# A linear-attention and MoE kernel: state products on four quarters of the array, the own term on the score diagonal, a rewritten prologue and routing

## The edit

- `mix_state` runs both halves of a pair interleaved, and the two heads of the second half put their result into each other's 64 columns of the array (`i ^ h`), so that four products with 64 rows and 64 columns use four different quarters. `to_rows` has a second form that puts the heads back.
- From the second pair on, the own term is no longer a product of `own_v` with the identity. GpSimd writes it on the diagonal of `score` (with zeros elsewhere), and `mask` copies the scores of earlier tokens over it with a predicated copy instead of multiplying with `later`.
- The expert choice of a batch is made inside the loop; only the last batch's is left for after it. The routing's matrices are bfloat16, the prefix over experts is one scan over all, the list is summed in PSUM and copied before the slot table is made, and ScalarE makes one of the `high_parts`.
- The first tiles are split into high and low parts straight from PSUM; six chunks of weights are loaded early instead of four; later tiles are flipped one step later.
- In the prologue the embeddings are handled first, `ident` is made first, the first keys are loaded from ScalarE's queue, and GpSimd's work for the first pairs is reordered. TensorE gets products without use (`START_WARM`, `NEXT_WARM`, `stay_warm`).

```diff
...
+    START_WARM, NEXT_WARM, LIST_WARM, TILE_WARM = 36, 10, 28, 4
...
-            def own_values(n):
+            def own_values():
+
+                pool.wait_ge(own_sum, 1)
+                pool.wait_ge(v_in[0], 32)
+                pool.tensor_tensor(out=own_v[:, :, :, 0:D], in0=vals[:, 0, :, :, 0:D],
+                                   in1=own[:, 0].unsqueeze(3).broadcast_to([P, CH, 2, D]), op=ALU.mult
+                                   ).then_inc(own_ready, 1)
+
+            def own_diagonal(n):
+
                 pool.wait_ge(own_sum, n + 1)
-                pool.wait_ge(v_in[n % RING], 32 * (n // RING + 1))
                 if n >= 2:
                     pool.wait_ge(mixed, 2 * (n - 1))
-                pool.tensor_tensor(out=own_v[:, n % 2, :, :, 0:D], in0=vals[:, n % RING, :, :, 0:D],
-                                   in1=own[:, n % 2].unsqueeze(3).broadcast_to([P, CH, 2, D]), op=ALU.mult
-                                   ).then_inc(own_v_ready, 1)
+                pool.affine_select(
+                    out=score[:, n % 2].rearrange("q c i t -> q (c i) t"),
+                    in_=own[:, n % 2].rearrange("q c i -> q (c i)").unsqueeze(2).broadcast_to([P, CH * 2, P]),
+                    compare_op=ALU.is_equal, fill=0.0, base=0, pattern=[[0, CH * 2], [-1, P]],
+                    channel_multiplier=1).then_inc(own_ready, 1)
             pool.wait_ge(suffix_ok, 2)
-            for n in range(2):
-                own_products(n)
-                own_times_u(n)
-            own_values(0)
+            own_products(0)
+            own_times_u(0)
+            own_products(1)
+            own_values()
+            own_times_u(1)
             for n in range(ALL - 1):
                 if n + 2 < ALL:
                     pool.wait_ge(suffix_ok, n + 2)
                     own_products(n + 2)
                     own_times_u(n + 2)
-                own_values(n + 1)
+                own_diagonal(n + 1)
...
+            act.dma_start(emb_in[:, :], emb).then_inc(small_in, 16)
+            act.dma_start(tau_col[:, :], tau.rearrange("(a b) -> a b", a=1).broadcast_to([P, 1])).then_inc(small_in, 16)
+            for i in range(2):
+                act.dma_start(raw["k"][:, 0, :, i, 0:D], k[0, i].rearrange("(c q) d -> q c d", q=P)
+                              ).then_inc(raw_in["k"][0], 16)
+            act.wait_ge(warm_ok, 1)
+            act.activation(squares[:, 0:1], ones[0:E, 0:1], ACT.Sqrt).then_inc(act_seq, 1)
+            act.wait_ge(small_in, 32)
+            act.wait_ge(act_seq, 1)
+            act.activation(squares[:, :], emb_in[:, :], ACT.Square, accum_out=emb_s[:, 0:1]).then_inc(emb_sq, 1)
+            act.wait_ge(emb_sq, 2)
+            act.activation(emb_s[:, 2:3], emb_s[:, 1:2], ACT.Sqrt).then_inc(emb_root, 1)
             take(0, "w")
...
-            act.wait_ge(hot_ready, 1)
-            for c in range(EARLY):
+            act.wait_ge(own_ready, ALL)
+            act.wait_ge(hot_kept, 1)
+            for c in range(3):
+                high_chunk(0, c)
+            act.wait_ge(placed, 1)
+            act.wait_ge(iotas, 6)
+            act.activation(high_parts[:, :, 0, :], high_hot[:, :, :], ACT.Copy, scale=tok_low[:, 0:1]
+                           ).then_inc(numbered, 1)
+            for c in range(3, EARLY):
                 high_chunk(0, c)
...
+            def first_x(t):
+
+                width = min(P, SLOT - P * t)
+                src = bank[t % 2][:, 0:DM].rearrange("q (c t) -> q c t", c=KD)
+                act.wait_ge(x_flipped, t + 1)
+                act.copy(xh[:, :, P * t:P * t + width], src[:, :, 0:width]).then_inc(xh_ok, 1)
+
             for t in range(reach(0)):
+                first_x(t)
                 square_tile(t)
...
             def embeddings():
-
+                dve.wait_ge(small_in, 32)
+                dve.wait_ge(emb_sq, 1)
+                dve.tensor_scalar(emb_s[:, 1:2], emb_s[:, 0:1], TINY, None, ALU.max).then_inc(emb_sq, 1)
...
+            def rows_matrix():
+                dve.wait_ge(consts, 1)
                 dve.wait_ge(emb_turned, 1)
+                for x in range(2):
+                    for i in range(2):
+                        rows = slice(64 * (i ^ x), 64 * (i ^ x) + D)
+                        mark(dve.tensor_copy(to_rows[rows, x, :, D * i:D * (i + 1)],
+                                             ident[rows, rows].unsqueeze(1).broadcast_to([D, PAIRS, D])))
+                settle()
                 for i in range(2):
...
@@ -954,10 +997,11 @@
                 s = 2 * n + h
                 dve.wait_ge(scored, s + 1)
                 if n:
-                    dve.wait_ge(mixed, s - 1)
+                    dve.wait_ge(own_ready, n + 1)
                 for i in range(2):
-                    dve.tensor_tensor(score[:, h, i].rearrange("q c t -> q (c t)"), bank[2 + i][:, 0:HALF * P],
-                                      later[:, :, :].rearrange("q c t -> q (c t)"), ALU.mult).then_inc(masked, 1)
+                    dve.copy_predicated(score[:, n % 2, HALF * h:HALF * (h + 1), i],
+                                        later[:, :, :].bitcast(I32),
+                                        bank[2 + i][:, 0:HALF * P].rearrange("q (c t) -> q c t", c=HALF)).then_inc(masked, 1)
...
+            def largest_of(b, after):
+                rows = slice(CH * b, CH * (b + 1))
+                dve.wait_ge(dots_ok, b + 1)
+                after(dve.tensor_reduce(out=best[:, :], in_=dots[:, rows, :], axis=AX, op=ALU.max))
+                after(dve.tensor_tensor(maxed[:, :, :], dots[:, rows, :],
+                                        best[:, :].unsqueeze(2).broadcast_to([P, CH, E]), ALU.is_equal))
+
+            def first_of(b, after):
+
+                rows = slice(CH * b, CH * (b + 1))
+                after(dve.tensor_tensor(maxed[:, :, :], maxed[:, :, :],
+                                        expert_no[:, :].unsqueeze(1).broadcast_to([P, CH, E]), ALU.mult))
+                after(dve.tensor_reduce(out=lead[:, :], in_=maxed[:, :, :], axis=AX, op=ALU.min))
+                dve.tensor_tensor(hot[:, :, rows], lead[:, :].unsqueeze(1).broadcast_to([P, E, CH]),
+                                  expert_no[:, :].unsqueeze(2).broadcast_to([P, E, CH]), ALU.is_equal
+                                  ).then_inc(hot_ready, 1)
...
+            embeddings()
             suffix_of(0)
             prefix_of(0)
             keys_of(0)
             receptance_of(0)
             suffix_of(1)
-            dve.wait_ge(emb_sq, 1)
-            dve.tensor_scalar(emb_s[:, 1:2], emb_s[:, 0:1], TINY, None, ALU.max).then_inc(emb_sq, 1)
-            own_of(0)
             dve.wait_ge(consts, 4)
             for n in range(ALL):
                 mask(n, 0)
-                if n + 1 < ALL:
+                if n + 1 < ALL and n:
                     own_of(n + 1)
+                if n == 0:
+                    own_of(0)
                 mask(n, 1)
                 if n == 0:
-                    embeddings()
+                    rows_matrix()
+                    own_of(1)
                     dve.tensor_scalar(earlier[:, :], later[:, 0, :], -1.0, None, ALU.add).then_inc(earlier_ok, 1)
                 if n + 1 < ALL:
                     prefix_of(n + 1)
                 carry(n)
+                if n > 1 and n % PAIRS == 0:
+                    add_dots(n // PAIRS - 1)
+                    largest_of(n // PAIRS - 1, after)
+                if n > PAIRS and n % PAIRS == 1:
+                    first_of(n // PAIRS - 1, after)
                 if n + 1 < ALL:
                     keys_of(n + 1)
                     receptance_of(n + 1)
@@ -1017,14 +1084,13 @@
                     judge()
                 if n + 2 < ALL:
                     suffix_of(n + 2)
-                if n and n % PAIRS == 0:
-                    add_dots(n // PAIRS - 1)
-            add_dots(B - 1)
-            dve.wait_ge(own_v_ready, ALL)
-
-
             dve.wait_ge(flag_ok, 1)
             plain = dve.value_load(bad_i[0:1, 0:1], min_val=0, max_val=1)
+            add_dots(B - 1)
+            largest_of(B - 1, after)
+            first_of(B - 1, after)
+            dve.wait_ge(own_ready, ALL)
+            dve.wait_ge(hot_ready, B)
...
+            dve.nop().then_inc(hot_kept, 1)
             settle()
-            dve.wait_ge(dots_ok, B)
-            after(dve.tensor_reduce(out=mx[:, :], in_=dots[:, :, :], axis=AX, op=ALU.max))
-            after(dve.tensor_tensor(t192[1][:, :, :], dots[:, :, :], tokens(mx), ALU.is_equal))
-            after(dve.tensor_tensor(t192[2][:, :, :], t192[1][:, :, :], experts(expert_no), ALU.mult))
-            after(dve.tensor_reduce(out=a[:, :], in_=t192[2][:, :, :], axis=AX, op=ALU.min))
-            dve.tensor_tensor(hot[:, :, :], a[:, :].unsqueeze(1).broadcast_to([P, E, NT]),
-                              expert_no[:, :].unsqueeze(2).broadcast_to([P, E, NT]), ALU.is_equal
-                              ).then_inc(hot_ready, 1)
```

(172 more changed lines are left out.)

156 lines of the change are left out of this document (66 added, 90 removed).

## The computation

```
# r, k, w, v: (4, 8, 768, 48) = batch, head, token, d        state: (4, 8, 48, 48)
for t in range(S):
    cur = (u * k_t) outer v_t                      # the token's own term
    y_t = r_t @ (state + cur)
    state = w_t[:, None] * state + k_t outer v_t
x = y as (3072 tokens, 384)
# MoE, E = 8: expert = argmax of normalised dots / tau; gate = its softmax probability
out[mask] = gate * (relu(x[mask] @ w1[e]) @ w2[e])
# second MLP: max(x @ m1, x @ m2, x @ m3), relu, @ m_out
```

## The kernel as it stood

| | us |
|---|---|
| time, median of 3 (range) | 777.75 (777.35 to 778.68) |
| the profiled execution's own time, its span | 777.89, 776.2 |
| TensorE matmuls busy in the span | 720.7 (93%) |
| DVE, ScalarE, GpSimd busy | 417.3 (54%), 300.7 (39%), 129.0 (17%) |
| granted TensorE clock 20 to 40 us | 0.66 |
| granted TensorE clock 200 to 210, 210 to 220, 220 to 230, 230 to 240 us | 0.62, 0.50, 0.50, 0.67 |
| granted TensorE clock in 40 to 200 and 240 to 500 us | 1.00 |

### Its profile

The page is one execution under the profiler, slowest core; times in us unless marked ns, Lnnn a source line. Parts: engine busy times, 40 slices in busy tenths (PEclk is TensorE's granted clock), DMA queues, the critical chain, the costliest instruction groups (busy, mean ns, idle before and its releaser), DMA issues.

```text
span 776.2 us, 13361 instructions
## 1 busy us (share of the span) xinstructions
PE 720.7 (93%) x5026; PEld 648.4 (84%) x5026; DVE 417.3 (54%) x659; ACT 300.7 (39%) x616; POOL 129.0 (17%) x121
## 2 busy tenths in 40 slices
PE   4599999999338999999999999999999999999995
PEld 3598999998228999999999998898898988988885
DVE  6688888887665666565445444423324233243231
ACT  4266666665225556555435544202202022021120
POOL 3534433340134232000000000010020110200102
PEclk9699999999759999999999999999999999999999
DMA  9988878951037575543343340000010000100001
GB/s 143 157 155 141 138 133 135 150 132 33 17 102 238 163 223 162 157 122 106 99 133 110 93 130 0 1 27 15 1 41 1 20 21 1 41 0 11 32 0 41
DMA packets 148683, 66.49 MB, mean 86 GB/s; under 512 B 119560, under 2 KB 146320, under 8 KB 148624
## 3 DMA queue, kind: packets, MB, share of 16 engines
q1 hardware_dynamic: 132752, 51.44, 30.8%
q0 software_dynamic: 3072, 9.54, 3.3%
q10 hardware_dynamic: 12800, 4.72, 2.6%
HBM read 56.14 MB, written 9.54 MB: 85 GB/s over the span
## 4 chain that ended last, share of the span: by engine, by line
PE 90%; DVE 3%; issue 3%; DMA 1%; POOL 1%; SPq 1%; ACT 1%; DVEq 0%; POOLq 0%; ACTq 0%
PE bank L1319 22%; PE bank L1321 22%; PE bank L1320 22%; PE bank L1347 4%; PE bank L1360 3%; PE bank L1425 3%; PE bank L1400 3%; PE bank L1405 3%; PE bank L1415 3%; PE bank L1380 2%; PE bank L1370 1%; DMA x_got<-x_tokens,slot_tok 1%; PE bank L1485 1%; DVE low_hot L1140 1%; POOL rku L560 0%
## 5 line engine op out<-in xcount | busy, mean ns | idle before, releaser
L1319 PE MATMUL bank<-bh,mh 128*128 128x512 f32 x324 | 127.4, 393 | 0.0
L1321 PE MATMUL bank<-bh,ml 128*128 128x512 f32 x324 | 126.7, 391 | 0.0
L1320 PE MATMUL bank<-bl,mh 128*128 128x512 f32 x324 | 125.7, 388 | 0.0
L623 POOL DMA_INDIRECT out_dram<-o_put,slot_tok x24 | 25.2, 1052 | 440.3 <-DVE o_put L1289 440.3
L1298 DVE TENSOR_TENSOR g<-bank,g 128x512 f32<-128x512 f32 x36 | 24.9, 692 | 122.6 <-ACT g L847 122.6
L1240 DVE SCALAR_TENSOR_TENSOR hl<-bank,hh 128x432 fp32r<-128x432 f32 x64 | 38.9, 607 | 77.6 <-ACT hh L802 73.2
L1319 PE MATMUL bank<-xh,w1h 128*128 128x432 f32 x192 | 71.8, 374 | 2.2 <-DVE xl L1193 2.2
L1321 PEld LDWEIGHTS bank<-bh,ml 128*128 128x128 f32 x324 | 60.6, 187 | 14.3
L1320 PEld LDWEIGHTS bank<-bl,mh 128*128 128x128 f32 x324 | 60.8, 188 | 13.1
L1319 PEld LDWEIGHTS bank<-bh,mh 128*128 128x128 f32 x324 | 60.9, 188 | 12.4
L847 ACT COPY g<-bank 128x512 f32<-128x512 f32 x36 | 21.1, 587 | 126.9 <-PE bank L1321 126.9
(11 more groups left out here) (191 smaller groups left out, 1395.3 us busy)
## 6 DMA issues: line engine op xcount, KB each, us to landing
w_raw<-in_moe_w_dram SPq DMA_DIRECT2D x79, 384.0 KB
raw_w<-in_w_dram SPq DMA_DIRECT2D x32, 144.0 KB, 4.1
raw_k<-in_k_dram SPq DMA_DIRECT2D x32, 144.0 KB, 4.4
raw_r<-in_r_dram SPq DMA_DIRECT2D x32, 144.0 KB, 4.5
vals<-in_v_dram SPq DMA_DIRECT2D x32, 144.0 KB, 3.4
x_tokens<-x_rows ACTq DMA_DIRECT2D x32, 144.0 KB, 3.8
w_raw<-in_moe_w_out_dram SPq DMA_DIRECT2D x3, 384.0 KB
x_got<-x_tokens,slot_tok POOLq DMA_INDIRECT x24
```

The source lines that it names most:

```text
L623: pool.indirect_dma_start(out=out, out_offset=bass.IndirectOffsetOnAxis(ap=slot_tok[:, n:n + 1], axis=0), in_=o_put[:, n % SB, :], in_offs ...
L1319: pe.matmul(dst, sh, mh_, start=first, stop=False)
L1320: pe.matmul(dst, sh, ml_, start=False, stop=False)
L1321: return pe.matmul(dst, sl_, mh_, start=False, stop=last)
```

## Measured

Faster: a run takes 1.3% less time than it did.

The changed kernel takes 767.34 us (median of 4, 765.55 to 769.48), the kernel before 777.55 us: a ratio of 0.9869, 95% interval 0.984 to 0.9898. It is faster by 10.2 us, where 25.8 us were forecast, and the time lies 3.3 us above the range.

A forecast was written before the change was run, and what follows sets the result against it. The prediction took DVE to become the loop's limit instead of TensorE, the rest staying TensorE-bound. Loop, prologue and routing savings gave 777.75 - 9 - 5 - 11.5, about 752 us, range 742 to 764 us.

The forecast's parts named there:

- GpSimd, busy 3.13 us of a pair's 10.63, has room: Loop over pairs: GpSimd, busy 3.13 us a pair, was said to have room.
- where it should have been -9: Loop over pairs: 0.65 us less per pair, over 15 pairs about 9 us less.
- DVE would set the pace, with 9.9 to 10.0 us per pair: Loop: TensorE needs some 8.8 us; DVE's 9.12, half a microsecond of mask wait and expert choice give 9.9 to 10.0.
- the expert choice in the loop costs about 0.3 us a pair: Loop over pairs: expert choice moved into the loop adds about 0.3 us to DVE's time per pair.
- the four quarters shorten a pair by up to 0.6 us while TensorE is the limit: State products in the loop, 14.4 us for 11 pairs: shrink by up to 0.6 us a pair if four quarters overlap.
- the predicated copy costs what the multiplication does: Mask in the loop: the predicated copy was taken to cost the multiplication's 553 ns.
- The rival that would have made the kernel slower, twice the price: Masks: copy at twice 553 ns, four add 2.2 us a pair, 24 us in all, about 785 us; slower: chance 0.05.
- Prologue, 5 us: Prologue, before ending with the second pair's scores at 39.21 us: should save about 5 us.
- the two reasons given: Prologue: earlier embeddings and the mask no longer waiting for the own sum, together about 5 us.
- Routing, 11.5 us: Routing to expert products: gather about 6.5 us earlier; direct splitting, earlier weights, full TensorE clock about 5 us more.

## Review

### Why the prediction was wrong

The main cause of the missing 15 us is a collision that the forecast did not price. In every pair from the second on GpSimd now writes the own term on the score diagonal (1.55 us), and in 10 of the 14 pairs between the second's and the last's scores it does so just when DVE starts a six-element operation or the scan of the prefix products behind it. DVE then stands still until GpSimd is done: 1.55 us instead of 0.16 for the one, or 2.77 us instead of 1.77 for the other. With that write left out from the third pair on and nothing else changed, the kernel took 750.04 us against 767.34 us for the whole change and 777.9 us before; with the write kept in full but made to wait until the scan was over, it took 756.93 us.

GpSimd's third operation of a pair (`own_v` before, the diagonal after), with DVE's first scan, second masks and six-element operation around it, in a regular pair of the kernel before and then of the changed one:

```profile
69.47 1.76 DVE L912 TENSOR_TENSOR_SCAN products<-decay,back_set 128x774 f32<-128x774 f32 x1
74.18 1.15 POOL L569 TENSOR_TENSOR own_v<-vals,own 128x576 f32<-128x576 f32 x1
74.33 1.02 DVE L959 TENSOR_TENSOR score<-bank,later 128x384 f32<-128x384 f32 x2 [0.54 <-PE bank L1360]
75.26 0.17 DVE L921 TENSOR_SCALAR fore_set<-products 128x6 f32<-128x6 f32 x1
```

```profile
44.20 1.77 DVE L955 TENSOR_TENSOR_SCAN products<-decay,back_set 128x774 f32<-128x774 f32 x1
47.97 1.07 DVE L1002 COPY_PREDICATED score<-later,bank 128x384 f32<-128x384 int32 x2 [0.42 <-PE bank L1424]
48.92 1.58 POOL L585 TENSOR_SCALAR_AFFINE_SELECT score<-own 128x1536 f32<-128x1536 f32 x1
48.93 0.16 DVE L964 TENSOR_SCALAR fore_set<-products 128x6 f32<-128x6 f32 x1
```

Point by point:

- **That GpSimd, busy 3.13 us of a pair's 10.63, has room.** This is the step that failed. There was room on GpSimd's own account, but beside the diagonal write DVE's six-element operation took 1.55 us instead of 0.16 and its scan 2.77 us instead of 1.77, and there the kernel before had hardly any slack. GpSimd's two products of receptance and key start when DVE's first scan ends and run beside the masks; its third operation starts 3.0 us after that scan. Before, it took 1.15 us and ended at 75.33 us, 0.02 us before the mask in front of the six-element operation did (75.35 us). After, it is 0.4 us longer, and DVE comes to the six-element operation earlier, since it no longer waits 0.87 us for the scores before the first mask: 3.0 us after the scan's end instead of 4.0, just when GpSimd starts its third operation. The stand-stills add up to 12.4 us in the trace, six of 1.4 and four of 1.0 us. The sum over the loop, from the second pair's scores to the last sum of the dots, was +7.1 us where it should have been -9.
- **That DVE would set the pace, with 9.9 to 10.0 us per pair.** The number is right but for the collision: without the diagonal write the 14 pairs took 139.93 us, 10.00 us each, 8.9 us less than before for a forecast of 9. But TensorE, forecast to need 8.8 us, was busy for 9.08 of a regular pair's 9.57 us and DVE for 9.05, and the chain that the profile follows goes through both; that DVE alone is the limit is not shown.
- **That the expert choice in the loop costs about 0.3 us a pair.** A little more: in the same run, pairs without it took 9.57 us, and of each four, three were longer, by 0.3 to 0.7 us and together by 1.65 us, 0.4 us a pair.
- **The clock.** For the loop the forecast did not have it. TensorE's new waits let the granted clock fall, to 0.83 in 120 to 140 us. This follows from the stand-still (without the diagonal write the clock is 1.00 from 40 to 180 us) and is the smaller part. Three pairs at a granted clock of 0.77 to 0.85 were together 4.8 us longer than the same pairs without the write, with 0.2 us of stand-still among them. With products without use in the wait the clock stayed at 1.00 and the loop was 2.1 us shorter, but the kernel took 766.81 us, the same.
- **That the four quarters shorten a pair by up to 0.6 us while TensorE is the limit.** The products did shrink, from 1.31 to 0.87 us for 20, but the wait for ScalarE's copy of the columns took it back: from the first state product to the rows 1.24 us before, 1.27 us after. With the own product back on TensorE, where this matters, a pair took 10.66 us against 10.63 before.
- **That the predicated copy costs what the multiplication does.** Right: 584 against 553 ns. The rival that would have made the kernel slower, twice the price, did not come about.
- **Prologue, 5 us.** Right in size: the second pair's scores start 5.2 us earlier. No run separates the two reasons given.
- **Routing, 11.5 us.** Right in sum, and in part by luck. It is 6.9 us up to the token list (forecast 6.5), then 1.9 us to the first expert product and 3.5 us after it (forecast 5 for both). But the clock was not full, as that part assumed: it was 0.66 in 220 to 230 us. And of the 3.5 us, 2.4 are a wait that the forecast did not name: before, TensorE waited that long for the fifth gathered tile among the first expert products, and with the tile flipped one step later there is no wait. In the 10 us from the first expert product the granted clock rose from 0.68 to 0.77; after the change, those products start 0.36 us apart up to 227.6 us, at a clock of 0.50, and 0.20 us apart from 228 us on, at 1.00.

What the traces show of the collision is this. Beside the diagonal, which reads the own sums, both the scan (two SBUF inputs, 2.77 us instead of 1.77) and the six-element operation (1.55 us instead of 0.16) stood still. With a GpSimd memset of 1.38 us in the diagonal's place, the six-element operation did, taking up to 1.39 us; the scan was never under way together with a memset. Six short GpSimd operations that only write (0.13 to 0.24 us each) ran inside a scan, which took 1.77 us, as it does alone. What makes DVE stand still no trace shows.

### What to carry to other kernels

When work moves from TensorE to GpSimd, don't ask only how busy GpSimd is, but what DVE runs at that time: here 1.55 us of GpSimd work cost DVE up to 1.4 us, on the path that set the end, and one wait that moved it behind the scan gave 10.4 us back. Look also at how close the two come in the kernel before: 0.02 us of slack was all there was. Even moved, the write left the loop only 0.5 us shorter than before the change, and keeping the own product on TensorE gave 763.43 us, less than the whole change's 767.34. A tiny DVE operation whose mean time is several times its shortest (1013 against 148 ns) is the sign to look for. And where products of two halves are interleaved for a denser array, see who waits for the first half: here TensorE waited 0.39 us for a copy that was hidden before.

### What the runs showed of the hardware

- The DVE operations of the loop with a PSUM input and one SBUF input took as long beside GpSimd's work as with GpSimd idle: the predicated copy at most 0.61 us beside it and 0.60 alone, the carry scan 0.64 and the state 0.41 us both ways. Those with two SBUF inputs that ran beside the diagonal write, which reads the own sums, stood still: the keys' multiplication took 1.61 instead of 0.95 us, the scan 2.77 instead of 1.77 us. Six GpSimd operations that only write, of 0.13 to 0.24 us, ran inside a scan, which took 1.77 us all the same.
- Two kinds with one SBUF input stood still too: the six-element operation, 1.55 us beside the diagonal and 1.38 us beside a memset instead of 0.16, and copies from SBUF to SBUF, 1.48 and 1.45 us beside GpSimd's multiplications instead of 0.25.
- Who waited changed between pairs whose recorded starts differ by hundredths of a microsecond: with GpSimd at 48.92 us and the six-element operation at 48.93 us the latter took 0.16 us, with 70.04 and 70.06 us it took 1.55 us. The recorded starts do not always tell: with 150.55 and 150.56 us it took 1.57 us, with 161.53 and 161.54 us 0.15 us. So the same loop had pairs of 9.57, 10.56 and 10.97 us without expert choice or a lower clock.
- Products of 64 by 64 on four quarters of the array overlapped more than on two: 20 products of 128 columns took 0.87 us, against 1.31 us on two quarters.
